# Row sums of the probabilities from pair additions on GpSimd, and cluster similarities from a stacked tile of queries and keys

**Profiler page.** The page is one execution under the profiler, slowest core; times in us unless marked ns, Lnnn a source line. Parts: engine busy times, 40 slices in busy tenths (PEclk is TensorE's granted clock), DMA queues, the critical chain, the costliest instruction groups (busy, mean ns, idle before and its releaser), DMA issues.

```text
span 892.0 us, 13732 instructions
## 1 busy us (share of the span) xinstructions
PE 870.7 (98%) x5091; PEld 673.0 (75%) x5091; DVE 494.3 (55%) x901; ACT 423.3 (47%) x741; POOL 120.8 (14%) x133
## 2 busy tenths in 40 slices
PE   5899999999999999999999999999999999999995
PEld 2565656556557888878887888888888888888885
DVE  6677878787644543646355546644534353534363
ACT  5577777777674222452244423343424242433350
POOL 4011111111111000003200230500000000005062
PEclk9999999999999999999999998999999999999998
DMA  5143544455464332324342361745254443527473
GB/s 129 37 116 108 165 120 116 117 160 155 150 199 145 118 102 91 115 95 154 130 141 94 107 217 48 222 144 182 97 184 142 165 150 120 176 94 272 159 238 147
DMA packets 80215, 125.42 MB, mean 141 GB/s; under 512 B 9018, under 2 KB 43834, under 8 KB 80160
## 3 DMA queue, kind: packets, MB, share of 16 engines
q1 hardware_dynamic: 75232, 110.38, 39.2%
q0 software_dynamic: 4928, 14.35, 4.5%
HBM read 89.12 MB, written 29.39 MB: 133 GB/s over the span
## 4 chain that ended last, share of the span: by engine, by line
PE 95%; ACT 2%; DVE 2%; issue 1%; POOL 0%; DMA 0%; POOLq 0%; ACTq 0%; DVEq 0%; SPq 0%
PE psum L1006 11%; PE psum L1007 11%; PE psum L1008 11%; PE psum L1021 10%; PE psum L1022 10%; PE psum L1023 10%; PE psum L909 7%; PE psum L870 5%; PE psum L891 4%; PE psum L892 4%; PE psum L913 3%; PE psum L1019 2%; PE psum L1018 2%; PE psum L830 2%; PE psum L1205 1%; PE psum L932 1%
## 5 line engine op out<-in xcount | busy, mean ns | idle before, releaser
L1021 PE MATMUL psum<-down_hi,hid_hi 128*128 128x512 f32 x384 | 151.2, 394 | 0.4 <-DVE hid_lo L1939 0.4
L1022 PE MATMUL psum<-down_lo,hid_hi 128*128 128x512 f32 x384 | 150.0, 391 | 0.0
L1023 PE MATMUL psum<-down_hi,hid_lo 128*128 128x512 f32 x384 | 149.9, 390 | 0.0
L1633 DVE TENSOR_REDUCE neg_max<-psum 128x1 f32<-128x768 f32 x96 | 91.3, 956 | 50.2 <-PE psum L870 50.1
L1512 ACT ACTIVATE hid_hi<-psum 128x448 fp32r<-128x448 f32 x64 | 34.8, 543 | 173.5 <-PE psum L1008 173.5
L1674 DVE TENSOR_TENSOR up_lo<-raw,up_hi 128x1024 fp32r<-128x1024 f32 x56 | 68.5, 1224 | 61.7 <-ACT down_hi L1348 61.7
L1999 DVE SCALAR_TENSOR_TENSOR hid_lo<-psum,hid_hi 128x384 fp32r<-128x384 f32 x64 | 35.6, 557 | 111.5 <-ACT hid_hi L1512 111.4
L1302 ACT ACTIVATE probs<-psum 128x384 f32<-128x384 f32 x192 | 86.5, 487 | 17.2 <-PE psum L892 16.2
L1007 PE MATMUL psum<-sx_lo,up_hi 128*128 128x448 f32 x256 | 93.6, 366 | 0.0
L1006 PE MATMUL psum<-sx_hi,up_hi 128*128 128x448 f32 x256 | 93.6, 366 | 0.0
L1008 PE MATMUL psum<-sx_hi,up_lo 128*128 128x448 f32 x256 | 93.5, 365 | 0.0
(11 more groups left out here) (238 smaller groups left out, 1453.5 us busy)
## 6 DMA issues: line engine op xcount, KB each, us to landing
raw<-in_moe_w SPq DMA_DIRECT2D x64, 512.0 KB, 4.3
raw<-in_moe_w_in SPq DMA_DIRECT2D x24, 512.0 KB, 3.6
raw<-in_moe_w_out SPq DMA_DIRECT2D x24, 512.0 KB, 5.1
slot_x<-zeros SPq DMA_DIRECT2D x7, 1024.0 KB, 6.1
slot_rows<-slot_x SPq DMA_DIRECT2D x8, 768.0 KB, 6.7
raw_q<-in_q SPq DMA_DIRECT2D x30, 192.0 KB, 3.3
raw_k<-in_k SPq DMA_DIRECT2D x30, 192.0 KB, 3.7
slot_y<-y_sb SPq DMA_DIRECT2D x7, 768.0 KB, 3.6
```

The source lines that it names most:

```text
L1021: mm(dst, hid_hi[:, held, cols], down_hi[:, slot, f % GP], start=(f == 0), stop=False)
L1022: mm(dst, hid_hi[:, held, cols], down_lo[:, slot, f % GP], start=False, stop=False)
L1023: return mm(dst, hid_lo[:, held, cols], down_hi[:, slot, f % GP], start=False, stop=(f == pieces - 1))
L1633: dv.tensor_reduce(neg_max[:, m % 2, i:i + 1], psum[:, held:held + 2, 0:HALF], AX.XY, ALU.max, negate=True)\
```

**Starting point.**

- time, median of 3 runs: 892.79 us (889.96 to 893.12)
- time of the profiled execution: 893.76 us
- its span in the profile: 892.0 us
- granted TensorE clock, mean: 0.992
- TensorE (PE) busy: 870.7 us, 98%
- VectorE (DVE) busy: 494.3 us, 55%
- ScalarE (ACT) busy: 423.3 us, 47%
- GpSimd (POOL) busy: 120.8 us, 14%
- chain that ended last: PE 95%, ACT 2%, DVE 2%

**Task.**

```python
def _attn_ref(q, k, v, centroids):
    q_n, k_n, c_n = ...  # each divided by its norm
    q_assign = np.argmax(np.einsum('bhsd,hcd->bhsc', q_n, c_n), axis=-1)
    k_assign = np.argmax(np.einsum('bhsd,hcd->bhsc', k_n, c_n), axis=-1)
    mask = q_assign[:, :, :, None] == k_assign[:, :, None, :]
    scores = scale * np.matmul(q, k.transpose(0, 1, 3, 2))
    scores = np.where(mask, scores, -1000000000.0)
    scores = scores - np.max(scores, axis=-1, keepdims=True)
    attn = np.exp(scores)
    attn = attn / (np.sum(attn, axis=-1, keepdims=True) + 1e-09)
    return np.matmul(attn, v).astype(np.float32)
...
# then x -> gelu(x @ w_in) @ w_out, and a top-2 mixture of 8 experts over the result
```

**Patch.** The probabilities of units 0 and 2, and of 1 and 3, of each batch are added on POOL into `pairs`, and TensorE sums the pairs over their rows, in four groups of 192 columns, after both `weighted` steps. The sums of a head then lie in four pieces; ScalarE gathers them with four copies and VectorE's `head_sum` is gone. `likeness` reads one tile in which queries lie over keys (`stacked`, loaded on top of the old loads), with centroids laid out in blocks, in three groups of 256 columns; `similarity` makes two transposes where it made three. The orders of ScalarE's and VectorE's lists change around these. `pairs` and `stacked` use memory of later weight buffers.

```diff
@@ -174,6 +177,14 @@
         raw2 = alloc(ctx, "raw2", [P, STAGES, GP, DM], F32)
         up_hi = alloc(ctx, "up_hi", [P, RING, DC, GROUP], F32R)
         up_lo = alloc(ctx, "up_lo", [P, RING, DC, GROUP], F32R)
+        lend = ExitStack()
+        alloc(lend, "first_groups", [P, (RING - 2) * GP * DM], F32)
+        pairs = alloc(lend, "pairs", [P, 4, HALF], F32)
+        alloc(lend, "rest_of_groups", [P, 2 * GP * DM - 4 * HALF], F32)
+        alloc(lend, "first_low_groups", [P, (RING - 2) * GP * DM], F32)
+        stacked = alloc(lend, "stacked", [P, 2, S], F32)
+        lend.close()
+        assert 4 * HALF <= 2 * GP * DM and 2 * S <= 2 * GP * DM
         down_hi = alloc(ctx, "down_hi", [P, RING, GP, DM], F32R)
         down_lo = alloc(ctx, "down_lo", [P, RING, GP, DM], F32R)
 
@@ -205,8 +216,8 @@
         cen = alloc(attn, "cen", [P, D], F32)
         cen2 = alloc(attn, "cen2", [P, 2, D], F32)
         cen_s = alloc(attn, "cen_s", [P, 4], F32)
-        cen_t = alloc(attn, "cen_t", [P, H * C + PAD - C], F32)
-        sim_t = alloc(attn, "sim_t", [P, HALF], F32)
+        cen_t = alloc(attn, "cen_t", [P, H, 2, C], F32)
+        sim_t = alloc(attn, "sim_t", [P, THIRD], F32)
         best = alloc(attn, "best", [P, 2 * J, 1], F32)
         hit = alloc(attn, "hit", [P, 2 * J, C], F32)
         first_hit = alloc(attn, "first_hit", [P, 2 * J, 1], F32)
...
@@ -500,6 +512,13 @@
                         sp.dma_start(dst[half * D:(half + 1) * D], src[n])\
                             .then_inc(qk_first_in if n == 1 else qk_in, DMA)
 
+            def load_stacked(m):
+
+                if m >= 2:
+                    sp.wait_ge(like_ready, 3 * (m - 1))
+                for half, src in enumerate((q_h, k_h)):
+                    sp.dma_start(stacked[half * D:(half + 1) * D, m % 2], src[m]).then_inc(stacked_in[m % 2], DMA)
+
             def load_values(n):
 
                 sp.dma_start(vx[:, n % 2], v_h[n]).then_inc(v_in[n % 2], DMA)
@@ -517,12 +536,14 @@
                             .then_inc(x_in[n // H], DMA)
 
             sp.dma_start(cen[:], centroids.rearrange("h c d -> (h c) d")).then_inc(cen_in, DMA)
+            load_stacked(0)
             load_rows(0)
+            load_stacked(1)
             load_rows(1)
             load_values(0)
             low_rows(sp, 0, 1)
-            sp.wait_ge(prep_free, prep["like 0"] + 1)
             load_rows(2)
+            load_stacked(2)
             load_values(1)
             for b in range(B):
                 sp.dma_start(noise_sb[:, b * J:(b + 1) * J, :].rearrange("p j e -> p (j e)"),
@@ -539,14 +560,14 @@
                 return zeros[:].rearrange("p (a n) -> p a n", a=1).broadcast_to((P, count, DM))
 
             low_rows(sp, 2, 1)
-            sp.wait_ge(prep_free, prep["like 2"] + 1)
             load_rows(3)
+            load_stacked(3)
             sp.wait_ge(zeros_set, 1)
             for n in range(1, HEADS - 1):
                 if n + 3 < HEADS:
                     low_rows(sp, n + 2, 1)
-                    sp.wait_ge(prep_free, prep[f"like {n + 2}"] + 1)
                     load_rows(n + 3)
+                    load_stacked(n + 3)
                 sp.wait_ge(batch_done, UNITS * n)
                 load_values(n + 1)
                 if n == HEADS - 4:
@@ -699,9 +720,27 @@
 
             pool.wait_ge(low_first, 4)
 
+            def pair(n, b):
+
+                first = UNITS * n + BATCH * b
+                for half in range(2):
+                    if first >= 2 * BATCH:
+                        pool.wait_ge(batch_done, first - BATCH)
+                    pool.wait_ge(probs_ready, first + 3 + half)
+                    nc.gpsimd.tensor_tensor(pairs[:, (first // 2 + half) % 4], probs[:, (first + half) % HELD, 0:HALF],
+                                            probs[:, (first + 2 + half) % HELD, 0:HALF], ALU.add)\
+                        .then_inc(pair_ready, 1)
+
             for n in range(HEADS):
-                refine(n)
-                x_low(n)
+                pair(n, 0)
+                if n:
+                    refine(n - 1)
+                pair(n, 1)
+                if n:
+                    x_low(n - 1)
+                pair(n, 2)
+            refine(HEADS - 1)
+            x_low(HEADS - 1)
 
             def when(sem, value):
                 wait_apart(pool, pool_passed, sem, value)
@@ -819,18 +858,14 @@
             def likeness(m):
 
                 if m == 0:
-                    pe.wait_ge(cen_act, 1)
-                if m == 1:
-                    pe.wait_ge(qk_first_in, 4 * DMA)
-                else:
-                    pe.wait_ge(qk_in, max(m, 1) * (4 * DMA))
+                    pe.wait_ge(cen_act, 2)
+                if m != 1:
                     pe.wait_ge(prep_free, prep[f"like {m}"])
-                for w, rows in enumerate(raw_rows(m)):
-                    for half in range(2):
-                        last = mm(psum[group(2 * w + half), 4 if m == 1 else 7, 0:HALF],
-                                  cen_t[:, m % H * C:m % H * C + PAD], rows[:, half * HALF:(half + 1) * HALF],
-                                  start=True, stop=True)
-                        last.then_inc(sim_first if m == 1 else like_ready, 1)
+                pe.wait_ge(stacked_in[m % 2], 2 * DMA * (m // 2 + 1))
+                for g in range(3):
+                    mm(psum[group(g), 4 if m == 1 else 7, 0:THIRD],
+                       cen_t[:].rearrange("p h w c -> p (h w c)")[:, m % H * PAD:(m % H + 1) * PAD],
+                       stacked[:, m % 2, g * THIRD:(g + 1) * THIRD], start=True, stop=True).then_inc(like_ready, 1)
 
             def similarity(m):
 
@@ -838,10 +873,15 @@
                     pe.wait_ge(sim_first_out, 1)
                 else:
                     pe.wait_ge(prep_free, prep[f"sim {m}"])
-                for i in range(J // 2):
-                    last = nc.tensor.transpose(psum[:, 4 if m == 1 else 7, i * P:(i + 1) * P],
-                                               sim_t[:, i * P:(i + 1) * P], ident[:])
+                for i in range(2):
+                    last = nc.tensor.transpose(psum[:, 4 if m == 1 else 7, i * P:i * P + PARTS],
+                                               sim_t[0:PARTS, i * P:(i + 1) * P], ident[0:PARTS, 0:PARTS])
                 last.then_inc(sim_first if m == 1 else prep_ready, 1)
+
+            def tile_of(w, j):
+
+                g, i = divmod(j, 2)
+                return i * J + 2 * g + w
 
             def turn_onehot(m):
 
@@ -851,7 +891,8 @@
                 for i in range(J // 2):
                     for g in range(4):
                         dst = psum[group(g), 4 if m == 1 else 7, 0:HALF // 2].bitcast(BF16)
-                        last = nc.tensor.transpose(dst[:, i * P:(i + 1) * P], onehot[:, 4 * i + g], ident_b[:])
+                        last = nc.tensor.transpose(dst[:, i * P:(i + 1) * P], onehot[:, tile_of(g // 2, g % 2 * (J // 2) + i)],
+                                                   ident_b[:])
                         if i == J // 2 - 1:
                             last.then_inc(sim_first if m == 1 else turns_ready, 1)
 
...
@@ -909,22 +949,25 @@
                     return mm(psum[group(g), 5, 0:WIDE], vx[:, n % 2, c, group(dims)],
                               probs[:, (first + 2 * i + half) % HELD], start=(c == 0), stop=(c == J - 1))
 
-                def summed(i, half):
-                    mm(psum[group(2 * i + half), 6, 0:HALF], ones_t[:],
-                       probs[:, (first + 2 * i + half) % HELD, 0:HALF], start=(b == 0), stop=(b == J // 2 - 1))
+                def summed(g):
+                    part, half = divmod(g, 2)
+                    cols = slice(part * QUARTER, (part + 1) * QUARTER)
+                    return mm(psum[group(g), 6, cols], ones_t[:], pairs[:, (first // 2 + half) % 4, cols],
+                              start=(b == 0), stop=(b == J // 2 - 1))
 
                 pe.wait_ge(probs_ready, first + 2)
                 for g in range(4):
                     weighted(0, g)
-                for half in range(2):
-                    summed(0, half)
                 pe.wait_ge(probs_ready, first + 4)
-                for half in range(2):
-                    summed(1, half)
+                for g in range(4):
+                    weighted(1, g)
                 if between is not None:
                     between()
+                if b == 0 and n:
+                    pe.wait_ge(shift_ready, 4 * n)
+                pe.wait_ge(pair_ready, first // 2 + 2)
                 for g in range(4):
-                    weighted(1, g).then_inc(batch_done, 1)
+                    summed(g).then_inc(batch_done, 1)
 
             def idle_rows(count, at):
 
@@ -1238,21 +1281,21 @@
             nc.scalar.preload_act_table_set(EXP_AND_LN)
             act.wait_ge(cen_tr, 1)
             act.wait_ge(cen_cleared, 1)
-            copy(cen_t[0:D, 0:P], psum[0:D, 6, 0:P], ACT.Copy).then_inc(cen_act, 1)
```

(100 more changed lines are left out.)

**Outcome.** Slower: a run takes 1.2% more time than it did.

The changed kernel takes 903.12 us (median of 4 runs, 902.56 to 903.76), the kernel before 892.87 us in the runs beside it: ratio 1.0124, 95% interval 1.0109 to 1.014. It is slower by 1.2%, where 876 us was predicted. The profiled execution took 903.0 us, with a span of 901.0 us.

What follows compares the result with a forecast made beforehand. TensorE, busy 25.00 of 25 us in attention, was taken as the bound. 20.6 us won over 16 heads, less 3 for waits and 1 for the start, nets about 17: 876 us, range 869 to 884.

Steps and rivals of the forecast that it cites:

- TensorE's saving: Attention, TensorE's path: narrower sums, similarities and transposes return 1.3 us a head, 20.6 us over 16 heads.
- The split: TensorE's terms per head: column sums return 0.97 us, similarities 0.22, one transpose fewer and narrower ones an estimated 0.1.
- I take 0.2 us a head, 3 us in all: Attention heads: TensorE sometimes waits for a row maximum, an exponential or a pair sum, at this cost.
- The second failed step: POOL has room for six additions per head at 1.01 to 1.18 us, 8.8 of 13.7 us busy.
- The rival that was named: Sums in 48 batches each expose a POOL addition of 1.1 us: 53 us lost, 925 us; not expected, slower 0.05.
- The start: First loads of queries and keys grow by half and the start waits on them: 1 us lost.

**Why the prediction was wrong.**

**The main cause.** The change was slower because it put the division of the previous head later in VectorE's list, behind row maximum 5 and behind the copy of the turned maxima. ScalarE rounds the head's result between exponentials 9 and 10 of the next head, so it stood idle for 2.33 us in a head, and exponential 10 started 1.45 us after its scores were there (133.51 against 132.06 us). TensorE then lost 1.1 us per head waiting for it: in the head shown, a matmul of the turned scores that was due at about 132.95 us (0.17 us after the one before it) started at 134.03. With these two calls alone put back early, the kernel took 886.03 us in place of 903.12: 17.1 us, against a slowing of 10.3 us in all.

**TensorE's saving was right.** 1.3 us a head were forecast. The sums of a batch went from 0.65 to 0.32 us, as computed from their columns. With the late division and POOL's full additions both out of the way, a head takes 13.72 us against 15.07 before, 1.35 us less, and the kernel takes 874.26 us, close to the 876 us forecast. That kernel adds only 8 of 384 columns, so its results are wrong: it shows that the sum of TensorE's terms holds, and no correct kernel here came below 886.03 us. The split was a little off: the similarities from the stacked tile, tried alone on the kernel before, gave 0.21 us a head where 0.32 was put down. TensorE was the limit, and columns taken from it are time won, as long as the others keep up.

**The failed step: "I take 0.2 us a head, 3 us in all" for waits.** That number rested on the busy shares: ScalarE and VectorE at 85% and 83% of a shorter head, so there is room. With the division early and POOL's additions cut to 8 columns the kernel took 28.9 us less (874.26 against 903.12), where 3 were put down for all waits; only about 1.5 us of the 28.9 came in the start, before the first addition, and belong to neither. A busy share says nothing of where in an in-order list a result comes. The diff moved two calls on VectorE, and the chain behind them (the head's result head_x, then its rounding head_hi on ScalarE, then exponentials 10 and 11, then TensorE's score buffers) was never walked. The rows of the kernel before were there to be read:

```profile
128.08 0.61 DVE L1666 SCALAR_TENSOR_TENSOR head_x<-v_sb,off 128x384 f32<-128x384 f32 x1
128.72 0.52 ACT L1334 ACTIVATE head_hi<-head_x 128x384 fp32r<-128x384 f32 x1 [0.16 <-DVE head_x L1666]
128.84 0.95 DVE L1640 SCALAR_TENSOR_TENSOR qa<-psum,own_tile 6x768 fp32r<-6x768 f32 x1
130.04 0.87 ACT L1302 ACTIVATE probs<-psum 128x384 f32<-128x384 f32 x2 [0.79 <-PE psum L892]
```

There head_x started 0.76 us before the turned maximum was copied (qa), ScalarE waited only 0.16 us for it, and then still waited 0.79 us for the scores of exponential 10. So the rounding could move back by about 0.8 us before it delayed exponential 10; the change moved it further.

**The second failed step: POOL's additions were counted as free, since POOL had room.** POOL had the time, 0.99 us for each addition, as taken. But the same additions slowed an operation of VectorE with two inputs in SBUF from 1.01 to 1.72 us, the next row maximum came later, and TensorE waited 0.58 us a head before two of its score steps (0.35 and 0.23 us between starts beyond their own length). With POOL adding 8 columns in place of 384, the operation took 1.01 us again, these waits went, and the kernel took 891.49 us: 11.6 us less, of which 1.3 came in the start, before POOL's first addition. The row maxima, with their one input in PSUM, kept their length: 956 ns before, 953 ns after. So this second cost is by itself about as large as the whole slowing of 10.3 us: with either of the two out of the way the kernel was no slower than before (886.03 and 891.49 us against 892.8), and the change lost because it had both. The addition and that operation (kb) in the timeline of the changed kernel:

```profile
121.72 1.10 POOL L730 TENSOR_TENSOR pairs<-probs 128x384 f32<-128x384 f32 x1 [0.75 <-ACT probs L1345]
121.88 1.77 DVE L1652 SCALAR_TENSOR_TENSOR kb<-ka,split_k,raw_k 128x768 fp32r<-128x768 f32 x1
```

The Trainium skill names this in "SBUF — State Buffer", section "Who interferes with whom": a VectorE instruction with two SBUF inputs contends with a GpSimd instruction that reads SBUF; the contention is an exclusive lock, in which the order of issue decides who blocks, while a VectorE instruction with at most one SBUF input, outside the 2-port performance modes, does not contend. The trace agrees: kb started at 121.88 us, 0.16 us after an addition that ran to 122.82, and took 0.76 us longer than alone. If it had waited for the end of the addition, it would have ended at about 123.83 us (an estimate, 122.82 and 1.01); it ended at 123.65. Only POOL's width was varied, so the lock itself is the page's explanation, and what is shown is that the length of kb follows POOL's width.

**The rival that was named was the wrong one.** The feared case was that each batch would wait for a whole addition, 53 us in all. In the steady heads no wait of TensorE for a pair shows, as forecast. It did wait in the last two heads, where no scores of a further head stand between `weighted` and the sums; that this is the reason was not tested. Waits of TensorE from 255 to 276 us in the changed kernel (total, times, longest):

```profile
PE psum L955 <- POOL pairs L730: 3.3, 3, 1.2
PE psum L932 <- ACT probs L1345: 2.8, 2, 1.5
PE psum L949 <- ACT probs L1345: 1.4, 1, 1.4
```

The last heads grew from 42.49 to 47.98 us, 5.5 of the 10.4 us by which the dense layer starts later. Both causes have a part in it: 4.6 us came back with the division put back early, and 3.1 us with POOL's additions narrowed to 8 columns.

**The start came out near the forecast, in part by luck.** 1 us was put down for it, since the first loads grow and the start waits on them. Where `likeness` of head 3 starts, the changed kernel is 1.37 us late (43.27 us against 41.90). The loads do have a part: ScalarE now stands waiting for the keys of head 1, where before it had them in time,

```profile
13.64 0.84 ACT L1311 ACTIVATE qa<-raw 128x768 fp32r<-128x768 f32 x1 [2.12 <-DMA raw<-in_k]
```

and the first scores of all start 0.71 us late, at 16.61 us against 15.90. By the time of the scores for row maximum 2 of head 1 the kernel is 1.74 us late, 30.39 us against 28.65. The 1 us between the two came while TensorE ran at its lower clock (last section), which the forecast did not have; no run separates it.

**What to carry to other kernels.**

When a change moves calls in the hand-written list of an engine, walk each moved result to its consumer, and on through that engine's own list to whatever stands behind it. Room by busy share is no answer: here ScalarE stood 2.33 us waiting for the moved result, and that cost 1.1 us a head on TensorE, whose waiting matmul needs nothing from the moved calls. Work given to POOL is not free for VectorE where both read two inputs from SBUF; look in the trace for VectorE's two-input operations under the new POOL spans. To place the additions beside row maxima from PSUM instead is what follows from their unchanged length; no run here tried it. A change that loses for its order can be worth keeping for its work: with the order mended it took 886.03 us, 0.7% less than before.

**What the runs showed of the hardware that was not expected.**

The granted clock of TensorE falls in the start of every kernel with the stacked tile, earlier and for longer than before, and the five of them differ in how long it stays down. Busy time by stretches from the start of the span (stretch, its length, then PE, PEld, DVE, ACT, POOL, clock, DMA share, GB/s), first the kernel before:

```profile
10.00:15.00 5.00, 3.21 (x33) 1.27 (x30) 3.50 (x9) 3.61 (x7) 0.00 (x0) 1.00 0.04 11
15.00:20.00 5.00, 3.52 (x26) 2.23 (x27) 4.37 (x7) 3.17 (x5) 3.14 (x2) 1.00 0.82 209
20.00:25.00 5.00, 3.30 (x14) 2.11 (x12) 3.72 (x5) 2.56 (x6) 0.54 (x1) 0.88 0.08 7
```

The changed kernel:

```profile
10.00:15.00 5.00, 3.68 (x26) 1.17 (x26) 4.72 (x12) 2.33 (x4) 0.00 (x0) 0.69 0.73 160
15.00:20.00 5.00, 3.39 (x10) 2.78 (x10) 2.72 (x4) 3.86 (x6) 2.44 (x2) 0.50 0.98 238
20.00:25.00 5.00, 4.76 (x23) 1.92 (x23) 3.68 (x5) 1.92 (x4) 1.25 (x1) 0.50 0.30 45
```

The kernel before with only the similarities taken from the stacked tile, a later stretch:

```profile
30.00:35.00 5.00, 3.95 (x14) 3.85 (x14) 4.86 (x8) 3.00 (x5) 0.00 (x0) 0.50 0.15 41
```

Before, the clock is at its upper level, 2.4 GHz, until after 20 us, and it is below it for a part of the time from 20 to 30 us (0.88 and then 0.78). In every kernel with the stacked tile it falls to 1.2 GHz (0.50) between 10 and 20 us. Ahead of that TensorE has less to do than before: the similarities of head 0 take 0.63 to 1.08 us in place of 1.50, and from 5 to 10 us TensorE is busy for 4.08 to 4.68 us in place of 5.00. The loads are also still running from 10 to 15 us (a DMA share of 0.73 against 0.04). With the stacked tile alone the clock stays at 1.2 GHz until after 35 us, though TensorE is busy for 5.00 of the 5 us from 20 to 25, and its first stage is 4.1 us longer in this execution. These are single profiled executions, and no run changed the start by itself, so why the clock falls, what decides how long it stays, and how much of the lost time is its doing, is open.
